# Attention with q, k and V laid out in advance, in tiles of 32 queries by 64 keys, ahead of a routed expert layer

## What was changed

The host now gives q and k transposed (head dimension on the partitions, two heads per half), once in order of position and once in order of residue, and V in the blocks of 64 keys that each tile needs, with a column of ones behind each head. A local unit is 4 tiles of 32 queries by 64 keys, a strided one 2 groups of 3 residues (54 positions, padded to 64); there are 18 local and 22 strided units. TensorE first writes the mask into the score banks as a bf16 product of the identity and a mask of 0 and -8e9, and the scores are added to it. The column of ones makes the sums in the product with V. The scale is applied in the exponential, ScalarE copies the transposed probabilities, and SyncE issues the stores. The loads are four large ones for each batch, with room for two batches. The loops over batches are written out. Lines left out below ("...") are those of the masks' making, of names, most of `_laid_out`, and what is removed (`transpose_qk`, `copy_qkT`, the loads by unit, `mask_max`, `inverse`, `copy_probsT` on VectorE and the loops over them).

```diff
+QB = 32
+KW = 64
+LBLOCKS = S // QB
+GR = 3
+SGROUPS = -(-STRIDE // GR)
+GCOLS = GR * STEPS
+SPAD = (SGROUPS - 1) * GCOLS + KW
+LU = B * LBLOCKS // 4
+SU = B * SGROUPS // 2
+UNITS = [("local", n) for n in range(LU)] + [("stride", n) for n in range(SU)]
+def batches(unit):
+    kind, n = unit
+    per, step = (LBLOCKS, 4) if kind == "local" else (SGROUPS, 2)
+    return n * step // per, (n * step + step - 1) // per
+UNITS.sort(key=lambda u: (batches(u)[1], 1 if u[0] == "local" else 2 * (batches(u)[0] == batches(u)[1]), u[1]))
+LAST_USE = [max(i for i, u in enumerate(UNITS) if batches(u)[0] == b) for b in range(B)]
+FIRST_END = [max(i for i, u in enumerate(UNITS) if batches(u)[1] == b) for b in range(B)]
+NU = len(UNITS)
+XR = 4
-NEG = -1e9
+NEG = 8e9
...
+            def load_batch(b):
+                r = b % 2
+                values_l = v_l[:, b * LBLOCKS:(b + 1) * LBLOCKS, :, :]
+                values_s = v_s[:, b * SGROUPS:(b + 1) * SGROUPS, :, :]
+                if b == 0:
+                    sp.dma_start(q_loc[r][:, :, 0:P], qk_l[b, :, :, 0:P]).then_inc(ql_first, 16)
+                    sp.dma_start(v_loc[r][:, :, :, :], values_l).then_inc(vl_loaded[r], 16)
+                    sp.dma_start(q_loc[r][:, :, P:S], qk_l[b, :, :, P:S]).then_inc(ql_loaded[r], 16)
+                    sp.dma_start(q_str[r][:, :, :], qk_s[b]).then_inc(qs_loaded[r], 16)
+                    sp.dma_start(v_str[r][:, :, :, :], values_s).then_inc(vs_loaded[r], 16)
                 else:
+                    sp.dma_start(q_str[r][:, :, :], qk_s[b]).then_inc(qs_loaded[r], 16)
+                    sp.dma_start(v_str[r][:, :, :, :], values_s).then_inc(vs_loaded[r], 16)
+                    sp.dma_start(q_loc[r][:, :, :], qk_l[b]).then_inc(ql_loaded[r], 16)
+                    sp.dma_start(v_loc[r][:, :, :, :], values_l).then_inc(vl_loaded[r], 16)
+            def store(n):
+                kind, m = UNITS[n]
+                sp.wait_ge(attn_copied, n + 1)
+                if kind == "local":
+                    sp.dma_start(X[m * P:(m + 1) * P, 0:HL * DH], x_out[:, n % XR, :]).then_inc(x_stored[n % XR], 16)
+                    return
+                by_residue = X[:, HL * DH:D].rearrange("(b i r) d -> b r i d", b=B, r=STRIDE)
+                for half in range(2):
+                    b, g = divmod(2 * m + half, SGROUPS)
+                    res = min(GR, STRIDE - g * GR)
+                    sp.dma_start(by_residue[b, g * GR:g * GR + res],
+                                 x_out[half * KW:half * KW + res * STEPS, n % XR, :]).then_inc(x_stored[n % XR], 16)
...
...
+            for n in range(NU):
+                store(n)
+                if n == LAST_USE[0]:
+                    load_batch(2)
+                    expert_chunk(ONE(0), 0, 2)
+                    expert_chunk(ONE(0), 1, 3)
+                if n == LAST_USE[1]:
+                    load_batch(3)
+                if n == LAST_USE[2] + 2:
+                    all_stored(sp, FIRST_END[1])
                     for t in range(2 * MTT):
                         load_x(t)
             for ch in range(2, EC):
                 expert_chunk(ONE(0), ch, ch, before=ch - 1)
...
+            def exps(n):
+                r = n % 2
+                act.wait_ge(scores_rel, n + 1)
+                if n >= 2:
                     act.wait_ge(probsT_ready, n - 1)
+                act.activation(probs[:, r, :, :, :], s_rel[:, r, :, :, :], ACT.Exp, scale=SCALE).then_inc(probs_ready, 1)
+            def copy_probsT(n):
+                act.wait_ge(probsT_ready, n + 1)
+                if n >= 2:
+                    act.wait_ge(attn_ready, n - 1)
+                act.activation(probs_t[:, n % 2, :, :],
+                               ps[:, 6 + n % 2, 0:2 * P].rearrange("p (c t) -> p c t", c=2),
+                               ACT.Copy).then_inc(probsT_copied, 1)
+            exps(0)
+            for n in range(NU):
+                copy_probsT(n)
+                if n + 1 < NU:
+                    exps(n + 1)
...
+            def put_mask(i, start, below, high):
+                dve.tensor_scalar(m_a[:, :], cols64[:, :], below, None, start)
+                then(dve.tensor_scalar(m_b[:, :], cols64[:, :], high, None, ALU.is_le))
+                then(dve.tensor_tensor(m_a[:, :], m_a[:, :], m_b[:, :], ALU.mult))
+                for pair in range(2):
+                    last = dve.tensor_scalar(masks[:, i, pair, :], m_a[:, :], NEG, -NEG, ALU.mult, ALU.add)
...
+            def row_max(n):
+                r = n % 2
                 dve.wait_ge(scores_ready, n + 1)
+                src = ps[:, 2 * r:2 * r + 2, 0:2 * KW].rearrange("p b (c n) -> p b c n", c=2)
+                dve.tensor_reduce(neg_max[:, r, :].rearrange("p (b c) -> p b c", b=2), src, AX.X, ALU.max,
+                                  negate=True).then_inc(max_ready, 1)
+                if n >= 2:
                     dve.wait_ge(probs_ready, n - 1)
+                dve.wait_ge(max_ready, n + 1)
+                dve.tensor_tensor(s_rel[:, r, :, :, :].rearrange("p c b n -> p b c n"), src,
+                                  neg_max[:, r, :].rearrange("p (b c) -> p b c", b=2).unsqueeze(3)
+                                  .to_broadcast([P, 2, 2, KW]), ALU.add).then_inc(scores_rel, 1)
+            def normalise(n):
+                r = n % 2
+                dve.wait_ge(attn_ready, n + 1)
+                src = ps[:, 4:6, 0:2 * (DH + 1)].rearrange("p b (c d) -> p b c d", c=2)
+                by_bank = rinv[:, r, :].rearrange("p (b c) -> p b c", b=2)
+                dve.tensor_scalar(by_bank.unsqueeze(3), src[:, :, :, DH:DH + 1], 1e-9, None, ALU.add).then_inc(sum_ready, 1)
                 dve.wait_ge(sum_ready, n + 1)
+                dve.reciprocal(rinv[:, r, :], rinv[:, r, :]).then_inc(rinv_ready, 1)
+                if n >= XR:
+                    dve.wait_ge(x_stored[n % XR], stored_by(n - XR))
                 dve.wait_ge(rinv_ready, n + 1)
+                dve.tensor_tensor(x_out[:, n % XR, :].rearrange("p (c b d) -> p b c d", c=2, b=2),
+                                  src[:, :, :, 0:DH],
+                                  by_bank.unsqueeze(3).to_broadcast([P, 2, 2, DH]),
                                   ALU.mult).then_inc(attn_copied, 1)
...
+            for n in range(NU):
+                if n + 1 < NU:
+                    row_max(n + 1)
+                if n >= 1:
+                    normalise(n - 1)
                 if n in EARLY_SPLITS:
...
+            def put_masks(n):
+                kind, m = UNITS[n]
+                if n == 0:
+                    pe.wait_ge(cst_act, 1)
+                    pe.wait_ge(masks_ready, 1)
+                if n >= 2:
+                    pe.wait_ge(scores_rel, n - 1)
+                firsts = [j for j in range(4) if (4 * m + j) % LBLOCKS == 0] if kind == "local" else []
+                which = 3 if kind == "stride" else {(): 0, (0,): 1, (2,): 2}[tuple(firsts)]
+                for hp in range(2):
+                    mm_(ps[:, n % 2 * 2 + hp, 0:2 * KW], ident_h[:, :], masks[:, which, :, :].rearrange("p c n -> p (c n)"),
+                        start=True, stop=False, skip_group_check=True)
+            def scores(n):
+                kind, m = UNITS[n]
+                last = None
+                if kind == "local":
+                    for b in sorted(set(batches(UNITS[n]))):
+                        pe.wait_ge(ql_loaded[b % 2] if n else ql_first, (b // 2 + 1) * 16)
                     for pair in range(2):
+                        for j in range(4):
+                            b, blk = divmod(4 * m + j, LBLOCKS)
+                            k0 = max(blk - 1, 0) * QB
+                            for hp in range(2):
+                                rows = slice(hp * DH, (hp + 1) * DH)
+                                last = mm_(ps[j * QB:(j + 1) * QB, n % 2 * 2 + hp, pair * KW:(pair + 1) * KW],
+                                           q_loc[b % 2][rows, pair, blk * QB:(blk + 1) * QB],
+                                           q_loc[b % 2][rows, 2 + pair, k0:k0 + KW],
+                                           start=False, stop=True, skip_group_check=True)
+                else:
+                    for b in sorted(set(batches(UNITS[n]))):
+                        pe.wait_ge(qs_loaded[b % 2], (b // 2 + 1) * 16)
+                    for pair in range(2):
+                        for half in range(2):
+                            b, g = divmod(2 * m + half, SGROUPS)
+                            cols = slice(g * GCOLS, g * GCOLS + KW)
+                            for hp in range(2):
+                                rows = slice(hp * DH, (hp + 1) * DH)
+                                last = mm_(ps[half * KW:(half + 1) * KW, n % 2 * 2 + hp, pair * KW:(pair + 1) * KW],
+                                           q_str[b % 2][rows, pair, cols], q_str[b % 2][rows, 2 + pair, cols],
+                                           start=False, stop=True, skip_group_check=True)
```

(176 more changed lines are left out.)

231 lines of the change are left out of this document (45 added, 186 removed).

## The computation

```python
# q, k, v: (4, 8, 576, 64), float32; stride = 32
scores = scale * np.matmul(q, k.transpose(0, 1, 3, 2))
rel = pos[:, None] - pos[None, :]
mask_local = (rel >= 0) & (rel < stride)                    # heads 0 to 3
mask_strided = (rel >= 0) & (pos[None, :] % stride == pos[:, None] % stride)   # heads 4 to 7
scores = np.where(masks[None, :, :, :], scores, -1000000000.0)
attn = np.exp(scores - np.max(scores, axis=-1, keepdims=True))
attn = attn / (np.sum(attn, axis=-1, keepdims=True) + 1e-09)
attn_out = np.matmul(attn, v)
x = attn_out.transpose(0, 2, 1, 3).reshape(2304, 512)
# then: each row of x goes to the one of 8 experts (512 to 1024 to 512) with the largest logit,
# and every row through a normalised gated layer (512 to 1536 to 512)
```

## The kernel as it stood

| | before |
|---|---|
| median of 3 runs | 1051.64 us (1051.33 to 1051.77) |
| the profiled execution: time, span | 1053.82 us, 1052.2 us |
| TensorE busy | 987.4 us (94%) |
| VectorE busy | 467.3 us (44%) |
| ScalarE busy | 347.7 us (33%) |
| ScalarE, exponentials (L653): busy, idle before | 72.1 us, 82.5 us, until VectorE's maximum (L865) |
| granted clock, 12 to 200 us | 1.00 |
| moved by DMA, 12 to 100 us | 133 GB/s |
| DMA packets, those under 2 KB | 95265, 66240 |

### Profiler output for the unedited kernel

The page is one execution under the profiler, slowest core; times in us unless marked ns, Lnnn a source line. Parts: engine busy times, 40 slices in busy tenths (PEclk is TensorE's granted clock), DMA queues, the critical chain, the costliest instruction groups (busy, mean ns, idle before and its releaser), DMA issues.

```text
span 1052.2 us, 16640 instructions
## 1 busy us (share of the span) xinstructions
PE 987.4 (94%) x5258; PEld 867.8 (82%) x5259; DVE 467.3 (44%) x761; ACT 347.7 (33%) x918; POOL 233.8 (22%) x230
## 2 busy tenths in 40 slices
PE   7999998745999999999995899999999999999998
PEld 6888887634888888888884799999999999999997
DVE  3656668469163364662701553333333333332323
ACT  4555554321444444444442222211211211211111
POOL 1111111104464665664732100000000000000000
PEclk9999999976999999999997799999999999999999
DMA  8454443606443453551611300100000000000000
GB/s 208 106 135 102 105 115 110 194 31 247 143 154 129 166 198 120 200 199 50 220 50 37 124 1 22 40 11 21 30 10 20 30 10 20 30 0 0 31 1 30
DMA packets 95265, 90.70 MB, mean 86 GB/s; under 512 B 66240, under 2 KB 66240, under 8 KB 95232
## 3 DMA queue, kind: packets, MB, share of 16 engines
q1 hardware_dynamic: 84736, 67.68, 21.2%
q0 software_dynamic: 6896, 16.02, 4.9%
q10 hardware_dynamic: 3600, 6.57, 1.6%
HBM read 74.23 MB, written 16.00 MB: 86 GB/s over the span
## 4 chain that ended last, share of the span: by engine, by line
PE 88%; DVE 5%; DMA 2%; ACT 2%; issue 2%; SPq 0%; POOL 0%; ACTq 0%; DVEq 0%; POOLq 0%
PE ps L1460 29%; PE ps L1478 14%; PE ps L1383 14%; PE ps L1367 13%; PE ps L1244 5%; PE ps L1222 4%; PE ps L1232 3%; PE ps L1200 2%; PE ps L1395 2%; PE ps L1348 1%; PE ps L1296 1%; ACT probs L653 1%; DVE arena L966 1%; PE ps L1437 1%; DMA x_rows<-x_out 1%
## 5 line engine op out<-in xcount | busy, mean ns | idle before, releaser
L1460 PE MATMUL ps<-n_t,arena 128*128 (+1 forms) x1728 | 315.8, 337 | 1.4 <-DVE n_t L1127 1.4
L1460 PEld LDWEIGHTS ps<-n_t,arena 128*128 128x128 f32 x1728 | 306.0, 189 | 8.2 <-DVE n_t L1127 1.8
L1478 PE MATMUL ps<-arena,u_split 128*128 128x512 f32 x648 | 164.0, 397 | 0.9 <-DVE u_split L1140 0.9
L1367 PE MATMUL ps<-arena,x_t 128*128 x600 | 147.2, 402 | 5.3 <-issue 5.3
L1383 PE MATMUL ps<-arena,h_t 128*128 x600 | 147.9, 401 | 3.5 <-POOL h_t L558 3.5
L963 DVE CAST arena<-stage 128x2048 fp32r<-128x2048 f32 x39 | 67.0, 1718 | 178.6 <-PE ps L1383 174.8
L1478 PEld LDWEIGHTS ps<-arena,u_split 128*128 128x128 f32 x648 | 119.7, 188 | 24.2 <-ACT u_split L815 1.3
L1367 PEld LDWEIGHTS ps<-arena,x_t 128*128 128x128 f32 x600 | 114.0, 193 | 29.1 <-issue 5.9
L1383 PEld LDWEIGHTS ps<-arena,h_t 128*128 128x128 f32 x600 | 112.4, 191 | 29.6 <-issue 6.6
L1133 DVE TENSOR_TENSOR act_u<-act_u,ps 128x384 f32<-128x384 f32 x72 | 39.8, 553 | 183.9 <-ACT act_u L804 183.9
L558 POOL TENSOR_TENSOR h_t<-h_raw_t,h_t 128x512 fp32r<-128x512 f32 x50 | 88.3, 1768 | 115.2 <-ACT h_t L747 114.7
(11 more groups left out here) (151 smaller groups left out, 944.9 us busy)
## 6 DMA issues: line engine op xcount, KB each, us to landing
stage<-in_moe_w_dram SPq DMA_DIRECT2D x32, 1024.0 KB, 5.9
y_slots<-y_out ACTq DMA_DIRECT2D x25, 256.5 KB, 2.7
qk_in<-in_q_dram SPq DMA_DIRECT2D x48, 96.0 KB, 2.4
qk_in<-in_k_dram SPq DMA_DIRECT2D x48, 96.0 KB, 2.6
x_g<-x_rows SPq DMA_DIRECT2D x18, 256.0 KB, 3.1
out_dram<-o_buf SPq DMA_DIRECT2D x18, 256.0 KB, 2.1
v_in<-in_v_dram SPq DMA_DIRECT2D x24, 128.0 KB
stage<-in_moe_w_gate_dram SPq DMA_DIRECT2D x3, 1024.0 KB, 5.2
```

Source lines behind the costliest of these rows:

```text
L1367: last = mm_(ps[:, f, :], x_t[:, pa, cc, :], arena[:, bass.ds(off + col, 512)], start=cc == 0 and n == 0, stop=cc == KD - 1 and n == 2)
L1460: last = mm_(ps[:, 2 * n + j % 2, 0:MT], arena[:, col:col + P], rows, start=cc == 0 and i == 0, stop=cc == KD - 1 and i == 2)
L1478: last = mm_(ps[:, 4 + t, :], u_split[:, j % 2, pa, t * P:(t + 1) * P], arena[:, at + pb * CH:at + pb * CH + 512], start=j == 0 and i == 0 ...
```

## Forecast, written ahead of the run

TensorE was taken to bound the attention: 2,016 records at 70 ns make 141 us, plus 10 us of loads and masks, so last values near 151 instead of 196 us, a 45 us gain; predicted 1,004 us, range 965 to 1,042.

## Timing with the edit

Faster: a run takes 6.4% less time than it did.

The changed kernel takes 985.13 us (median of 5 runs, 980.68 to 986.68) against 1,051.77 us before: a ratio of 0.936, 95% interval 0.9344 to 0.9376, or 66.6 us less. The execution in the profile has a span of 978.8 us against 1,052.2; it is the quickest of the five, so its parts are compared with each other and the medians carry the size.

The account below looks back on a forecast made before the run.

Parts of the forecast that it names:

- TensorE sets the pace before the change: Attention before the router: TensorE busy 85.46 of 88 us between 12 and 100 us, units following at 3.7 us.
- It does so at full clock: Attention before the change: TensorE was taken to run at full granted clock between 12 and 100 us.
- The number of records, 2,016 instead of 1,152: TensorE in the attention: 68 records per local unit, 36 per strided one, 18 x 68 + 22 x 36.
- 70 ns a record, 141 us in all: TensorE's new attention records: priced near the 69 ns of the 32-row transposes at L1325, with loads expected to hide.
- VectorE takes 1.6 us a unit and stays below TensorE: VectorE in the attention: three 0.41 us passes plus two short inverse steps per unit, 64 us for 40 units.
- No term for a new wait: Attention sum: beyond 141 us of records it held only 10 us, for loads and masks.
- Last values near 151 us: End of the attention: last values near 151 us instead of 196, from 141 us of records plus 10 us.
- The rest stays as it is: After the attention: 7 us of last stores, the router and expert weights stay on the path; later work moves forward.
- A gain of 48 us: Whole kernel: the forecast stated a gain of 45 us and predicted 1,004 us; chance of faster 0.86.
- The faster outcome, column groups run together at 50 ns a record, about 965 us: TensorE in the attention: column groups run together at 50 ns, time falls to about 965 us; no separate chance.
- The slower outcome, 110 ns a record and 1,088 us: TensorE's narrow records do not overlap: 2,016 take 222 us, last values at 232 us; chance of slower 0.12.

## Afterwards

### Why the prediction had the direction right and the price of a record wrong

The kernel went from 1,051.77 to 985.13 us. The forecast was 1,004 us in a range of 965 to 1,042, a gain of 48 us where 66.6 us came.

*Main cause.* The new matmuls use tiles of 64 rows by 32 or 64 columns of TensorE's array, and those on different rows and columns work side by side. The attention's 1,856 score and value records cover 50.3 us, 27 ns each, though every one lasts 258 to 304 ns. With all of them put on one tile of the array, at the same number, size and order, a local record cost 113 ns and the kernel took 1,107.02 us, 5.3% slower than before the change. There the tiles of a unit also share their output addresses; the part of the rows (21 against 34 ns) is free of that, the part of the columns is not. The last values of the attention ended at 121.15 us in the changed kernel, at 196.56 us before and at 245.34 us with one tile.

The Trainium skill, "TensorE: Matmul & The Clock Gate", Part 3, says that small matmuls at different tile positions run concurrently, for row and for column tiles. The runs agree: 113 ns on one tile, 60 ns with alternating rows alone, 34 ns with spread columns alone, 21 ns with both, all for the same local form at the same clock level. It also says that a weight load overlaps with matmuls in flight only when their row groups differ. Here each matmul record has a load of its own (576 of each for the local scores), so by that sentence the records on one row half would have to go one after another. With one row half for all and only the columns spread, load and matmul together took 34 ns instead of 113, so here different columns are enough, and the measurement decides.

- *TensorE sets the pace before the change.* Right: it is busy 174.52 of the 184 us from 12 to 196 us. The step of 3.7 us a unit and its 24 records are read rightly.
- *It does so at full clock.* Wrong. The clock column shows 1.00, but a 128 by 128 transpose takes 421 to 423 ns at the attention's end before the change, and 270 to 300 ns from 202.6 us on, in the router. The shorter one is the level of 2.4 GHz, the longer that of 1.2 GHz. The attention's prices were read at the lower level, and the 69 ns of the logits' transposes at 223 us, after them, is put beside them as if the level were one.
- *The number of records, 2,016 instead of 1,152.* Right; the trace has 576 + 576 + 352 + 352 of scores and values and 160 of masks and transposes.
- *70 ns a record, 141 us in all.* This is the step that failed. It was taken from 32-row transposes of the logits, which follow each other on one tile, and no concurrency was in it beyond hidden weight loads. At the lower clock a local record costs 21 ns and a strided one 44 ns. All of TensorE's attention work, with masks and transposes, covers some 74 us up to 122 us, half of the 141.
- *VectorE takes 1.6 us a unit and stays below TensorE.* The size is right: its five steps last 0.42, 0.42, 0.15, 0.18 and 0.42 us. The place is right only in part. At the lower level of the clock TensorE still sets the pace (busy 10.30 of 10.80 us from 61.2 to 72.0 us, a unit every 1.8 to 2.3 us); at the upper one VectorE does (busy 4.30 of 5.00 us from 35.2 to 40.2 us, TensorE 3.72, a unit every 1.67 to 1.70 us). Over 12 to 120 us TensorE works 64%, VectorE 60%.
- *No term for a new wait.* The sum has 10 us for loads and masks and nothing for the stores within the attention. The change moved the stores of each unit's rows from GpSimd to SyncE, behind loads of 0.7 to 1.2 MB each and two weight chunks of 1 MB. VectorE stood 18.3 us in three waits for stores, the longest 9.3 us. With the stores put back on GpSimd these waits were gone and the kernel took 965.00 us, 0.9194 of the time before instead of 0.936, so the move cost some 17 us of what the tiles had won.
- *Last values near 151 us.* They end at 121.15 us. With TensorE's real 74 us in place of the 141, the same sum gives 84 us, 37 us too early; the waits for stores, short waits of the engines for each other and VectorE's splits of expert weights (1.8 us each, in four units) fill the rest. So the total came near partly by luck: a price more than twice too high stood in for waits that the sum left out.
- *The rest stays as it is.* Right within 2 us: 857.7 us after the last values against 855.6.
- *A gain of 48 us.* The sum's own terms give 45 us, or 1,007 us; the 1,004 us is 3 us below them and not worked out.
- *The faster outcome, column groups run together at 50 ns a record, about 965 us.* This was the mechanism that came, with rows as well as columns; the records cost 21 and 44 ns, less than was priced. The time did not follow, because TensorE's work no longer filled the attention. That the kernel with its stores on GpSimd takes 965.00 us is a coincidence.
- *The slower outcome, 110 ns a record and 1,088 us.* It was priced nearly right: on one tile the record costs 113 to 123 ns and the kernel takes 1,107.02 us. It did not come because the records do not share a tile.

The laid-out q and k are a smaller part. Given to the kernel before by themselves, with the transposes and copies of q and k gone, they brought 20.4 us (1,031.28 us), partly eaten by waits behind the large loads (9.6 us for stores). How the other 46 us divide between narrower tiles, masks on TensorE, sums in the value product and fewer units was not tried one by one; what was shown is that with all of them and no concurrent tiles the kernel loses 55 us.

### What to carry to other kernels

Before a matmul is cut into small ones, count how many different tiles of the array follow each other, in rows and in columns; spread over 2 by 4 tiles, 32 float32 records of 64 by 32 cost 0.68 us here, and on one tile 3.62 us at the same clock. Take a price only from a row whose tiles lie as the new ones will. When loads are gathered into a few large ones, look at what small stores or loads come after them in the same engine's stream, issue those from another engine, and count the buffers that wait for them: with GpSimd and four buffers VectorE waited for no store, and in the kernel before with q and k laid out, GpSimd and two buffers, 9.6 us.

### What the runs showed of the hardware that was not expected

*The clock column stands at 1.00 where the durations say otherwise.* The same transposes of `probs` in the changed kernel, all 128 by 128, from 36 to 48 us and then from 48 to 61 us (min, median, max ns):

```profile
L1166 PE MATMUL ps<-ident,probs x10: 273/300/330, 36.2 to 44.3; 128*128 128x128 f32 x10
```

```profile
L1166 PE MATMUL ps<-ident,probs x4: 422/447/475, 48.6 to 50.8; 128*128 128x128 f32 x4
```

The windows of the same kernel give the granted clock as 1.00 up to 43 us and 0.50 from 48 us:

```profile
36.00:43.00 7.00, 5.25 (x240) 3.87 (x231) 5.05 (x18) 2.60 (x8) 0.00 (x0) 1.00 0.49 142
48.00:52.00 4.00, 3.92 (x74) 2.96 (x73) 1.86 (x7) 1.38 (x4) 0.00 (x0) 0.50 0.99 419
52.00:61.00 9.00, 0.03 (x4) 0.00 (x0) 0.30 (x1) 0.00 (x0) 0.00 (x0) 0.50 0.85 300
```

300 and 447 ns are the two levels. In the kernel before, the column over the attention, the 128 by 128 transposes of `x`, and those of them up to 197 us:

```profile
12.00:196.00 184.00, 174.52 (x1122) 153.02 (x1123) 116.58 (x294) 94.60 (x421) 26.90 (x47) 1.00 0.51 130
```

```profile
L1283 PE MATMUL ps<-ident,x_g x72: 270/273/448, 192.1 to 219.6; 128*128 128x128 f32 x72
```

```profile
L1283 PE MATMUL ps<-ident,x_g x8: 421/421/423, 192.1 to 197.0; 128*128 128x128 f32 x8
```

The first four of these eight stand inside the attention, where the column says 1.00, next to a value burst of 1.39 us, the time that the same burst takes at 101 us. So that attention ran at the lower level although TensorE was 95% busy, and the changed kernel, with gaps, reached the upper one in 15 of its 40 units. The kernel with everything on one tile stayed at the lower level too, with TensorE busy without a gap: its transposes last 417 ns at least. Why these dense stretches do not rise was not tried. The level is not the cause of the gain: at the lower one alone, a score burst of 32 records is 0.68 us spread and 3.62 us on one tile. The kernel with the columns spread but one half of the rows stayed at the lower level too (417 ns at least), and its last values, at 136.81 us, still come 60 us earlier than before the change. An estimate of what the upper level brought: 15 units at 1.67 instead of 1.91 us, some 4 us.

The column and the durations part only before the level first rises. In the changed kernel two transposes take 0.69 us up to 33 us under a column of 1.00, and 0.44 us from 34.20 us on; after that the two agree (0.50 from 49 to 69 us and 0.69 us, 1.00 from 92 to 100 us and 0.44 us). In the kernels before and with everything on one tile the column is 1.00 through the whole attention, all of it before the first rise.

*An issue can itself take long.* In the changed kernel SyncE's small load of a gate and its broadcast of the norm's weights took 5.22 and 10.62 us to issue (L408 and L410) behind two batches of loads, and the first stores stood behind them.
